# Two-mixer kernel: fixed slots for the weight units, two store buffers, operands split a call ahead, loads in parts, sums on GpSimd

**Profiler page.** How to read it: one execution, slowest core, us unless ns; L and a number is a source line. 1 busy time by engine, 2 the same in 40 slices (tenths; PEclk the granted TensorE clock), 3 DMA queues, 4 the chain that set the end, 5 groups by cost and what they waited for, 6 DMA issues and landing times.

```text
span 1726.5 us, 19768 instructions
## 1 busy us (share of the span) xinstructions
PE 1532.1 (89%) x7584; PEld 1357.6 (79%) x7584; DVE 1086.4 (63%) x1167; ACT 697.5 (40%) x844; POOL 299.6 (17%) x309
## 2 busy tenths in 40 slices
PE   6999997689789688779899989998999899899999
PEld 5888886578678577668789878887888788788888
DVE  7878865474476278267469577566746665774266
ACT  5555554342343253253344343244334434432332
POOL 5677763311321313210000000000000000000000
PEclk9999999889899899989999999999999999999999
DMA  7888868768868868966857756864776577567656
GB/s 239 265 274 259 278 232 317 301 205 307 315 234 319 330 242 310 355 242 202 288 181 243 278 179 197 285 235 163 233 284 208 168 246 265 169 217 248 241 186 202
DMA packets 149373, 429.27 MB, mean 249 GB/s; under 512 B 13280, under 2 KB 42528, under 8 KB 149280
## 3 DMA queue, kind: packets, MB, share of 16 engines
q1 hardware_dynamic: 131808, 361.94, 61.8%
q0 software_dynamic: 17472, 66.07, 10.5%
HBM read 348.26 MB, written 79.69 MB: 248 GB/s over the span
## 4 chain that ended last, share of the span: by engine, by line
PE 62%; DMA 14%; DVE 12%; ACT 7%; issue 4%; POOL 1%; SPq 1%; DVEq 0%; ACTq 0%; POOLq 0%
PE ps L1082 20%; PE ps L1083 19%; PE ps L1084 19%; DMA w_scratch_C<-w_out 5%; DMA w_scratch_B<-w_out 3%; DMA w_ring<-w_scratch_B 3%; ACT w_out L519 2%; DMA xn<-y_scratch 2%; DVE x_lo L790 2%; DVE q_den L725 1%; ACT x_hi L535 1%; DVE w_out L796 1%; DVE o_lo L935 1%; DMA w_ring<-w_scratch_C 1%; POOL q_lo L440 1%
## 5 line engine op out<-in xcount | busy, mean ns | idle before, releaser
L1082 PE MATMUL ps<-x_hi,w_ring 128*128 128x462 f32 (+1 forms) x980 | 376.9, 385 | 90.2 <-ACT h L618 49.5
L1082 PE MATMUL ps<-o_hi,w_ring 128*128 128x462 f32 (+1 forms) x980 | 374.6, 382 | 67.0 <-DVE o_lo L935 60.2
L640 ACT CAST o_hi<-h 128x924 fp32r<-128x924 f32 (+1 forms) x245 | 234.2, 963 | 361.1 <-PE ps L1084 342.3
L1083 PE MATMUL ps<-x_lo,w_ring 128*128 128x462 f32 (+1 forms) x980 | 373.8, 381 | 0.0
L1084 PE MATMUL ps<-x_hi,w_ring 128*128 128x462 f32 (+1 forms) x980 | 372.9, 380 | 0.0
L1083 PE MATMUL ps<-o_lo,w_ring 128*128 128x462 f32 (+1 forms) x980 | 372.3, 380 | 0.0
L1084 PE MATMUL ps<-o_hi,w_ring 128*128 128x462 f32 (+1 forms) x980 | 371.9, 379 | 0.0
L935 DVE TENSOR_TENSOR o_lo<-h,o_hi 128x924 fp32r<-128x924 f32 (+1 forms) x245 | 275.9, 1130 | 140.9 <-ACT o_hi L640 140.8
L1082 PEld LDWEIGHTS ps<-x_hi,w_ring 128*128 128x128 f32 x980 | 190.3, 194 | 124.5 <-ACT h L618 53.4
L1082 PEld LDWEIGHTS ps<-o_hi,w_ring 128*128 128x128 f32 x980 | 190.8, 195 | 94.5 <-issue 65.9
L905 DVE TENSOR_TENSOR h<-ps,h 128x924 f32<-128x924 f32 (+1 forms) x105 | 117.2, 1116 | 165.0 <-PE ps L1084 164.9
(11 more groups left out here) (122 smaller groups left out, 1703.9 us busy)
## 6 DMA issues: line engine op xcount, KB each, us to landing
w_ring<-w_scratch_C SPq DMA_DIRECT2D x280, 512.0 KB, 3.5
w_ring<-w_scratch_B SPq DMA_DIRECT2D x210, 512.0 KB, 4.8
w_scratch_C<-w_out POOLq DMA_DIRECT2D x16, 1792.0 KB, 11.5
w_scratch_B<-w_out POOLq DMA_DIRECT2D x12, 1792.0 KB, 7.2
kt<-kT SPq DMA_DIRECT2D x32, 288.0 KB, 5.7
u_scratch<-u_out SPq DMA_DIRECT2D x32, 288.0 KB, 2.5
qt<-q SPq DMA_DIRECT2D x32, 256.0 KB, 4.3
ke<-k SPq DMA_DIRECT2D x32, 256.0 KB, 4.6
```

What stands on the lines that cost most here:

```text
L640: nc.scalar.copy(o_hi[:, g % RO, :, 0:c.n], src).then_inc(o_hi_made, 1)
L1082: mm(dst, a_hi, b_hi, start=start, stop=False, skip_group_check=onto)
L1083: mm(dst, a_hi, b_lo, start=False, stop=False, skip_group_check=onto)
```

**Starting point.**

| | before |
|---|---|
| time, median of 3 (lowest to highest) | 1726.64 us (1726.27 to 1731.54) |
| the profiled execution: its time, its span | 1728.29 us, 1726.5 us |
| TensorE busy, granted clock over the span | 1532.1 us (89%), 0.953 |
| VectorE busy | 1086.4 us (63%) |
| ScalarE busy | 697.5 us (40%) |
| GpSimd busy | 299.6 us (17%) |
| DMA | 429.27 MB, mean 249 GB/s |
| chain that ended last, by engine | PE 62%, DMA 14%, DVE 12%, ACT 7% |

**Reference program.**

```python
q_s = exp(q - max(q, axis=-1)); q_s = q_s / (sum(q_s, axis=-1) + 1e-09)
k_s = exp(k - max(k, axis=2));  k_s = k_s / (sum(k_s, axis=2) + 1e-09)
x = einsum('bhsd,bhde->bhse', q_s, einsum('bhsd,bhse->bhde', k_s, v))   # heads joined: [8, 576, 512]
# first mixer: tokens (576 -> 256 -> 576), then channels (512 -> 1536 -> 512)
h = maximum(x.T @ w_tok1, 0) @ w_tok2
u = x + h.T
x = u + maximum(u @ w_ch1, 0) @ w_ch2
# second mixer: normalise, then channels (512 -> 2048 -> 512)
xn = (x - mean(x)) / sqrt(var(x) + 1e-06) * g_ln
out = x + maximum(xn @ moe2_w_ch1, 0) @ moe2_w_ch2
```

**Change tried.**

- Eight weight units (UNITS_A) are prepared in stage A, where seven were; the other 20 stand at fixed entries (HI_AT): every fifth entry for the last four of the first mixer, every ninth for the second mixer's. There are two buffers for w_out, stored under two semaphores; the second shares its place with the last quarter of h, which only the second mixer uses. In stage A a unit's sums, rounding and store come a step later.
- The first two or three operands of a call that mixes out are split during the call before it, which changes where the split of the next tokens stands as well.
- The loads of xn and res go in four parts, issued between the entries' loads; the last store of a group goes into the next call; the first load of xn goes ahead of the first entries.
- The last 64 positions of qt, ke, vt and t1_lo are padded with zeros to 128 partitions, and their matmuls and transposes use all 128.
- In the second mixer the three sums between the products of a call that mixes out (12 instructions of 128x924 in each of five calls) are GpSimd's, not VectorE's.

The diff, cut:

```diff
+    UNITS_A = NB
+    HI_AT = {1 + 5 * i: UNITS_A + i for i in range(U0["C"] - UNITS_A)}
+    HI_AT.update({22 + 9 * i: U0["C"] + i for i in range(UNITS["C"])})
 
     def end(c, q):
...
@@ -157,13 +162,20 @@
                 u_out = sb("u_out", [P, NC, S], fp32, a)
             x_hi = sb("x_hi", [P, 7, 2, NMAX], f32r, u)
             x_lo = sb("x_lo", [P, 7, 2, NMAX], f32r, u)
-            h = sb("h", [P, 4, max(HC.values()), NMAX], fp32, u)
+            h = sb("h", [P, 4, HC["B"], NMAX], fp32, u)
             o_hi = sb("o_hi", [P, RO, 2, NMAX], f32r, u)
             o_lo = sb("o_lo", [P, RO, 2, NMAX], f32r, u)
...
+        w_out = (w_out0, last_pair[:, 0:14 * 2 * P].bitcast(f32r).rearrange("p (q s f) -> p q s f", q=7, s=2))
+        h_last = last_pair[:, :].rearrange("p (i c n) -> p i c n", i=4, c=2)
+
+        def hidden(i, e, n):
+
+            return h[:, i, 2 * e:2 * e + 2, 0:n] if 2 * e < HC["B"] else h_last[:, i, :, 0:n]
...
-            def load_x(pos):
-                if pos >= NSG:
+            def load_x(pos, c):
+
+                if c == 0 and pos >= NSG:
                     sp.wait_ge(y_stored, 64 * (pos - NSG + 1))
-                if pos > 0:
+                if c == 0 and pos > 0:
                     sp.wait_ge(x_lo_made, 7 * pos)
                 n = 2 * SIZES[pos % NSG]
-                sp.dma_start(xn[:, 0:NC * n].rearrange("p (c t) -> p c t", c=NC),
-                             tokens(source["BC"[pos // NSG]], pos % NSG)).then_inc(x_in, 16)
...
-            load_x(0)
             step(NB - 1, 0)
+            phase_a_over(sp)
             for c in CALLS:
-                if c.j == 0 and c.pos + 1 < NX:
-                    load_x(c.pos + 1)
...
+                for n in range(7 * c.epp):
+                    p, e = n // c.epp, n % c.epp
+                    if c.e0 + n + RW < ALL_ENTRIES:
+                        load_entry(c.e0 + n + RW)
+                    if c.pos == 0 and c.j == 0 and p in (0, 2, 4, 6):
+                        load_x(1, p // 2)
+                    if c.j in (1, 2) and p in (1, 4):
+                        load_res(c.pos, 2 * c.j - 2 + p // 4)
+                    if c.j < 0 and c.pos + 2 < NX and c.pos != NSG - 1 and p in (2, 3, 4, 5) and e == 0:
+                        load_x(c.pos + 2, p - 2)
+                    if c.j < 0 and c.pos == NSG - 1 and 13 <= n < 17:
+                        load_x(c.pos + 2, n - 13)
+                    if c.j < 0 and p in (4, 5, 6) and e == 1:
+                        store(c, p - 1, *((0, 1), (1, 1), (0, 0))[p - 4])
+                    if c.j == 0 and c.pos > 0 and p == 1:
+                        store(CALLS[c.index - 1], 6, 1, 0)
+            store(CALLS[-1], 6, 1, 0)
             sp.wait_ge(y_stored, 64 * NSG)
             sp.wait_ge(out_stored, 64 * NSG)
-
 
         @block.gpsimd
         def _(pool):
...
+            pool.wait_ge(consts_made, 5)
+            nc.gpsimd.memset(qt[tail, NT - 1, :], 0.0).then_inc(consts_made, 1)
+            nc.gpsimd.memset(t1_lo[tail, NT - 1, :].bitcast(fp32), 0.0).then_inc(consts_made, 1)
+            nc.gpsimd.memset(ke[tail, NT - 1, :], 0.0).then_inc(consts_made, 1)
+            nc.gpsimd.memset(vt[tail, NT - 1, :, 0:P], 0.0).then_inc(consts_made, 1)
             pool.wait_ge(consts_made, CONSTS - 1)
...
                     sub_q(i + 1, ST)
+                sum_unit(i - 1)
+                if later:
+                    lo_q(i + 1)
                 lo_unit(i - 1)
                 store_unit(i - 1)
-                if later:
-                    lo_q(i + 1)
-                if i < NB - 1:
-                    sum_unit(i)
 
             batches(step)
-            for n in range(NB - 1, U0["C"] + UNITS["C"]):
+            load_unit(NB)
+            sum_unit(NB - 1)
+            lo_unit(NB - 1)
+            store_unit(NB - 1)
+            for n in range(NB, U0["C"] + UNITS["C"]):
                 sum_unit(n)
...
 
+            def sum_o(c, p, e):
+
+                h11, h12, h22, h21 = [hidden(i, e, c.n) for i in range(4)]
+                if p == 2:
+                    pool.wait_ge(o_hi_made, c.g0 + c.epp + e + 1)
+                    pool.wait_ge(o_lo_made, c.g0 + c.epp + e + 1)
+                    nc.gpsimd.tensor_tensor(h12, h22, h12, ALU.subtract).then_inc(o_sum, 1)
+                if p == 4:
+                    pool.wait_ge(o_lo_made, c.g0 + e + 1)
+                    pool.wait_ge(o_sum, c.g0 // 7 * 3 + e + 1)
+                    nc.gpsimd.tensor_tensor(h11, h12, h11, ALU.subtract).then_inc(o_sum, 1)
+                if p == 6:
+                    pool.wait_ge(o_hi_made, c.g0 + 5 * c.epp + e + 1)
+                    pool.wait_ge(o_lo_made, c.g0 + 5 * c.epp + e + 1)
+                    nc.gpsimd.tensor_tensor(h21, h21, h12, ALU.subtract).then_inc(o_sum, 1)
+
+            for c in CALLS:
+                if c.stage == "C" and c.j < 0:
+                    for p in (2, 4, 6):
+                        for e in range(c.epp):
+                            sum_o(c, p, e)
 
 
         @block.scalar
...
                 act.wait_ge(wp_sum, 4 * (n + 1))
-                wait(act, wp_stored, 16 * n)
-                nc.scalar.copy(w_out[:, :, 0, :], w_op[:, n % 2, 0:7, :]).then_inc(wp_hi, 1)
+                wait(act, wp_stored[n % 2], 16 * (n // 2))
+                nc.scalar.copy(w_out[n % 2][:, :, 0, :], w_op[:, n % 2, 0:7, :]).then_inc(wp_hi, 1)
 
             def hi_x(pos, p):
...
@@ -591,11 +644,15 @@
                             exp_k(i + 1, ST[2 + c:3 + c])
                         if c >= 1:
                             hi_q(i + 1, ST[c - 1:c])
-                    if later == 0:
-                        for p in ((0, 1), (2, 3), (4, 5), (6,))[c]:
-                            hi_x(0, p)
+                    if later == 0 and c == 0:
+                        hi_x(0, 2)
+                    if later == 0 and c == 1:
+                        hi_unit(i)
+                        hi_x(0, 3)
                 if later:
                     hi_q(i + 1, ST[3:])
+                if later and not first:
+                    hi_unit(i - 1)
 
             exp_q(0, ST)
             hi_q(0, ST[0:2])
...
@@ -669,22 +727,29 @@
                             relu(c, 4)
                         if p == 5:
                             relu(c, 5)
-                        if c.stage == "B" and c.sg == 0 and (c.j, p) in ((0, 0), (0, 4), (1, 1), (1, 5), (2, 2)):
-                            hi_unit(NB - 1 + 2 * c.j + (p >= 4))
-                        if c.stage == "B" and 0 < c.sg < 4 and not last and p in (0, 4):
-                            hi_unit(U0["C"] + 6 * (c.sg - 1) + 2 * c.j + p // 4)
+                        if c.e0 + p in HI_AT:
+                            hi_unit(HI_AT[c.e0 + p])
                         if NSG - 1 <= c.pos < NX - 1 and c.j < 3:
                             norm(c, p)
-                        if last and c.pos + 1 < NX and c.pos != NSG - 1:
+                        if last and p < 5 and c.pos + 1 < NX and c.pos != NSG - 1:
                             hi_x(c.pos + 1, p)
+                        if last and p == 3:
+                            hi_o(CALLS[c.index + 1], 0, 0)
+                        if last and p == 5:
+                            hi_o(CALLS[c.index + 1], 0, 1)
+                        if last and p == 6 and CALLS[c.index + 1].epp > 3:
+                            hi_o(CALLS[c.index + 1], 0, 2)
                 else:
                     for n in range(7 * c.epp):
-                        hi_o(c, n // c.epp, n % c.epp)
-                        if c.stage == "B" and 0 < c.sg < 3 and n in (3, 11):
-                            hi_unit(U0["C"] + 6 * (c.sg - 1) + 4 + n // 11)
-                        if c.pos == NSG - 1 and n % 3 == 1:
-                            hi_x(NSG, n // 3)
-
+                        if n >= c.epp - 1:
+                            hi_o(c, n // c.epp, n % c.epp)
+                        if c.e0 + n in HI_AT:
+                            hi_unit(HI_AT[c.e0 + n])
+                        if c.pos + 1 < NX and c.pos != NSG - 1 and n in (c.epp, c.epp + 2):
+                            hi_x(c.pos + 1, 5 + (n > c.epp))
+                        if c.pos == NSG - 1:
+                            for p in {2: [0], 3: [1], 4: [2], 5: [3, 4], 9: [5], 10: [6]}.get(n, []):
+                                hi_x(NSG, p)
 
 
...
                 if c.j >= 0:
+                    last = c.j == G1S[c.stage] - 1
                     for p in range(7):
                         if p == 0 and c.j > 0:
                             relu_t1(CALLS[c.index - 1])
                         if p in (3, 4, 5):
                             take(c, p)
-                        if c.stage == "B" and c.sg == 0 and c.j == 0 and p in (1, 2, 5, 6):
-                            lo_unit(NB - 1 + p // 5, p - 1 if p < 5 else p - 5)
-                        if c.stage == "B" and c.sg == 0 and c.j == 1 and p in (2, 3, 5, 6):
```

(94 more changed lines are left out.)

106 lines of the change are left out of this document (49 added, 57 removed).

**After the run.** Faster: a run takes 7.2% less time than it did.

The changed kernel takes 1601.59 us (median of 4 runs, 1599.61 to 1610.38) against 1726.45 us before (4 runs, 1724.38 to 1731.54): ratio 0.9283, 95% interval 0.9243 to 0.9322. It is 125 us faster.

The account below looks back on a forecast made before the run. TensorE was taken to bound the two channel mixers from about 300 us on. The terms, 1727 - 47 - 18 - 40 - 10 + 15 + 2, gave 1629 us, shaded to 1625, range 1580 to 1680.

Parts of the forecast that it names:

- both kinds of wait that I named: TensorE's waits in the channel mixers: 47.0 us for ScalarE's copy out of PSUM, 27.2 and 33.0 us for o_lo.
- the units' term: Channel mixers, 300 to 800 us: four long waits ending with ScalarE's copy should go, -47 us, and clock come back, -18.
- the loads' with tails and stage A: Earlier and parted loads and the reordered end of the attention stage: -10 us; padded tails: at most +2 us.
- the passage's: Where mixing in gives way to mixing out: splitting first operands a call ahead cuts the waits on o_lo, -40 us.
- more waits on weights: Channel mixers: the same bytes in a shorter time, with DMA engines near full, bring new short waits on w_ring, +15 us.
- sums on GpSimd: Second mixer: 60 sums near 2.1 us each stay hidden, one per entry of 2.6 us; they matter little either way.
- a residue: Passage from mixing in to mixing out: a third of the o_lo waits (27.2 and 33.0 us) was expected to stay.
- The rival: GpSimd's sums on the second mixer's chain and full DMA queues making removed waits weight waits: about 1750 us; slower, chance 0.04.

**Why the prediction was right, and where its terms were off.**

I forecast 1625 us, range 1580 to 1680; 1601.6 us was measured, a gain of 125 us where I had 102. The direction, the place (the channel mixers, not stage A) and both kinds of wait that I named were right. That the sum came out within 24 us is partly luck: the units' term was 29 us too large, the loads' with tails and stage A about 33 too small, the passage's 9 to 20 too small, and the loss on GpSimd was not in the sum. The gain divides as follows, each part undone alone or on top of others; a range gives the values by medians and by ratios to the kernel before:

| part | forecast, us | measured, us |
|---|---|---|
| waits of ScalarE for a unit's store, with the clock | -65 | -36 |
| passage from mixing in to mixing out: operands split a call ahead | -40 | -30 to -36 |
| passage: new place of the next tokens' split | (in the 40) | -19 to -24 |
| a group's stores delayed | not named | -4, within the error |
| the rest: loads of xn and res in parts, padded tails, reordered stage A with its eighth unit | -10 +2 | -41 |
| more waits on weights | +15 | +9 in the waits (inside the rows above) |
| sums on GpSimd | 0 | +13 to +18 |

**Main cause.** The largest part that runs isolate, some 50 to 60 of 125 us, is the passage from the last call that mixes in to the one that mixes out. Before, ScalarE and VectorE were still splitting the next group's tokens when the last matmul of the call ended, then split the first operand, and TensorE stood still for 6.7 us. A passage of the second mixer before (12 us), and the same one after:

```profile
1180.00:1192.00 12.00, 5.33 (x20) 4.41 (x19) 10.21 (x10) 7.18 (x8) 0.00 (x0) 0.79 0.28 92
```

```profile
1076.00:1088.00 12.00, 11.64 (x56) 10.16 (x55) 9.93 (x10) 8.21 (x10) 0.00 (x0) 1.00 0.63 219
```

VectorE and ScalarE do as much in both, but what TensorE needs first is done first. I kept a third of these 60 us of waits as a residue, and named only the split ahead. The residue was wrong: with both parts the long waits are gone (0.4 us at a passage of the second mixer). Two parts of the diff share the gain: with the operands split late the changed kernel took 1637.2 us instead of 1601.6, and on a kernel without that, without the new slots and buffer and without GpSimd's sums, the old place of the tokens' split took the time from 1662.6 to 1686.5 us (what this place is worth with the operands split ahead, no run shows).
```profile
1182.03 0.38 PE L1084 MATMUL ps<-x_hi,w_ring 128*128 128x462 f32 x1
1189.08 0.72 PE L1082 MATMUL ps<-o_hi,w_ring 128*128 128x462 f32 x1 [6.67 <-DVE o_lo L935]
...
1189.98 0.59 PE L1084 MATMUL ps<-o_hi,w_ring 128*128 128x462 f32 x1
```

```profile
1189.00:1194.00 5.00, 4.92 (x13) 4.31 (x14) 3.02 (x3) 0.50 (x1) 0.00 (x0) 0.51 0.00 0
```

The Trainium skill, "TensorE: Matmul & The Clock Gate", Part 1, says that the engine is at half rate by default and that activity releases it; these rows agree (0.51 behind the idle 6.7 us, and 1.00 over the 68 us from 1194 on).

**The units' waits** (forecast -47 and -18 of clock, measured -36). The mechanism was right: the third rounding in a row waited up to 14 us for the store of the unit before it, and with one buffer and the old slots 45.1 us of waits for ScalarE's copy came back. What failed is to count the waits as if nothing behind them changed: spread out, the units' work falls into the mixing-out calls as well, and with it bunched again those calls were up to 8.9 us shorter, which gave back a third. I also took slots and second buffer as one remedy in two parts. Each alone removes the waits (new slots with one buffer 1611.9 us, old slots with two buffers 1598.0 us, neither 1638.0 us), so the even spacing, which looks like the main idea of the change, brings nothing once the second buffer is there.

**Loads earlier and in parts** (forecast 10 with stage A, and 2 lost to the tails; measured about 41 in all). With everything else of the mixers taken back but these, the kernel took 1690.3 us, still 2.4% below the kernel before. What the kernel before has in its place is seen at a group's start: SyncE issued the 1.8 MB load of xn ahead of two entries, and TensorE had a gap that no engine explains:

```profile
1107.71 0.42 SPq L334 DMA_DIRECT2D xn<-y_scratch  x1
1108.59 2.87 SPq L325 DMA_DIRECT2D w_ring<-w_scratch_C  x2
```

```profile
1117.72 0.45 PE L1082 MATMUL ps<-x_hi,w_ring 128*128 128x462 f32 x1 [1.57 <-issue]
```

VectorE, too, waited 9.2 us in that call for the tokens, and came 1.4 us late with an operand of a matmul. The 26.9 us of TensorE's gaps that no engine explains I saw as small change and did not add up. Only 2 to 6 us of the 41 are stage A, which holds the tails too. In the four mixing-in calls of groups 6 to 9 alone, where these loads are nearly all in which the two kernels still differ (ScalarE's squares for the normalisation are ordered more finely as well), the time was 20 us less and these waits were gone. The loads were not undone alone, so how the rest divides stays open.

**The sums on GpSimd** (forecast: matter little either way; measured: a loss of 13 us, 18 by the ratios). With them back on VectorE the changed kernel took 1588.9 us. What failed was to take the price of a sum from GpSimd's nearest subtraction, 2.1 us, and to ask only whether that fits into an entry's 2.6 us. Alone it fits (2.2 us). But while it runs, a VectorE operation with both operands in SBUF stands still, and the other way round: o_lo took 2.1 to 3.1 us instead of 1.12, a sum 2.9 to 3.1 instead of 2.2, and TensorE, which had no idle time in these calls before, waited 2.3 us in each of four. The 60 sums took 67 us (60 x 1.11) off VectorE and lengthened what was left by more: it was busy 1110 us without them and 1091 with them back, and in one such call 57.5 us with 38 instructions, against 53.2 with 50.

The trace of the kernel before had shown this already, in the first mixer, where GpSimd sums the weight units' blocks. An o_lo that met four such sums (GpSimd's rows last) took 3.42 us and ended 1.0 us after the third; the fourth, in whose line the median is 0.74 us, took 1.50. (The profile has the o_lo begin 0.33 us ahead of the first of them; starts on GpSimd are rough.)

```profile
649.01 3.42 DVE L935 TENSOR_TENSOR o_lo<-h,o_hi 128x924 fp32r<-128x924 f32 x1
```

```profile
650.72 0.72 POOL L403 TENSOR_TENSOR w_op<-w_op 128x256 f32<-128x256 f32 x1
651.52 1.50 POOL L405 TENSOR_TENSOR w_op<-w_op 128x256 f32<-128x256 f32 x1
```

The Trainium skill, "SBUF — State Buffer", section "SBUF: two separate sides", describes this as a port pair that VectorE and GpSimd share, as "an **exclusive lock**, not a bandwidth split", taken for a whole instruction by whichever comes first, a VectorE operation with two SBUF inputs or a GpSimd one that reads SBUF. This case's traces agree: in the changed kernel two o_lo that met one of the 60 sums (2.10 and 3.10 us long) each ended 1.0 us behind that sum's end, while the addition that reads PSUM kept its 1.11 us.

**The rival** (waits turned into waits on weights) happened in small: the waits on w_ring rose from 11.5 to 20.3 us, with the DMA engines at 0.89 from 257 to 750 us.

**What to carry to other kernels.**

Put what the busiest engine needs first ahead of work that has time, at every change from one kind of call to the next: waits of 3 to 7 us there, ten times over, were worth more (50 to 60 us) than the rarer ones of up to 13 us (36 us), and after the 6.7 us one TensorE ran for 5 us at a granted clock of 0.51. Where a second buffer and a wider spacing cure the same wait, count the cure once, and look at what the calls lose into which the spread work falls. Issue a large load that is not urgent ahead of time and in parts, not in one piece ahead of small loads that are. Before moving an elementwise operation with two SBUF operands from VectorE to GpSimd, ask what VectorE does in that time: if it works on two SBUF operands too, the two take turns, and the move makes both slower.

**What the runs showed of the hardware that I had not expected.**

The exclusion is of whole instructions and depends on the operands. o_lo (two operands in SBUF) had a median of 1.12 us before and with the sums on VectorE, and up to 3.1 us beside GpSimd's sums; four sums in a row with o_lo between them took 3.06 to 3.08 us each, about 2.0 us of their own and VectorE's 1.03. The addition from PSUM was not slowed once: its 70 instances lie between 1.093 and 1.122 us.
